# Layer 2's output turned by VectorE in 32x32 blocks instead of by TensorE, and both loops written out

## The edit

Layer 2's output is no longer turned by TensorE. VectorE transposes acc_a straight out of PSUM, and y_b2 from SBUF, within 32x32 blocks, into `out_t`; a block then holds 32 features of a token in a row, so the store moves runs of 32 floats (128 bytes), in eight transfers a tile instead of one. VectorE waits for the stores of the tile before, and second_product waits for VectorE's transpose of acc_a instead of ScalarE's copy. The three slots of layer 2 now rotate by the count of pairs, since no turn takes one. The hardware loops of both layers are written out as straight code.

```diff
-        out_t = sb("out_t", [P, BLOCKS, D])
+        out_t = sb("out_t", [P, TOK + TOK // 2])
...
         def second_product(pe, s, layer, i, c):
...
-            if r == 0 and t > 0:
+            if r == 0 and s.earlier and i * BATCH + t > 0:
+                pe.wait_ge(out_ready, tiles(i, t, 2) - 1)
+            elif r == 0 and i * BATCH + t > 0:
                 pe.wait_ge(s.y_a_ready, tiles(i, t))
...
         def take_last_output(act, i, t):
             act.wait_ge(s2.g_free, pairs(i, G_BUFS + PAIRS * (t + 1)))
-            act.wait_ge(s2.y_free, tiles(i, t + 1))
+            if i * BATCH + t > 0:
+                act.wait_ge(out_ready, tiles(i, t, 2))
             act.activation(y_b2[0:DB, :], acc_b[DB:P, 0:HALF], ACT.Copy).then_inc(s2.y_b_lo_ready, 1)
             act.activation(y_b2[DB:P, :], acc_b[0:DB, HALF:TOK], ACT.Copy).then_inc(s2.y_b_lo_ready, 1)
-            act.activation(y_a[:], acc_a[:], ACT.Copy).then_inc(s2.y_a_ready, 1)
+
+        def wait_stored(eng, i, t):
+
+            n = i * BATCH + t - 1
+            eng.wait_ge(out_stored[n % BATCH], 16 * STORES * (n // BATCH + 1))
+
+        def turn_output_a(dve, i, t):
+            dve.wait_ge(s2.g_free, pairs(i, G_BUFS + PAIRS * (t + 1)))
+            if i * BATCH + t > 0:
+                wait_stored(dve, i, t)
+            dve.transpose(out_t[:, 0:TOK], acc_a[:]).then_inc(out_ready, 1)
+
+        def turn_output_b(dve, i, t):
+            dve.wait_ge(s2.y_b_ready, tiles(i, t + 1))
+            dve.transpose(out_t[:, TOK:TOK + HALF], y_b2[:]).then_inc(out_ready, 1)
...
-            with eng.Fori(0, LOOPED) as i:
-                for c in range(1, IT_PAIRS + 1):
-                    step1(i, c)
-            for i in range(LOOPED, ITERS - 1):
+            for i in range(ITERS - 1):
                 for c in range(1, IT_PAIRS + 1):
                     step1(i, c)
...
-            with eng.Fori(0, ITERS - 1) as i:
+            for i in range(ITERS):
                 for c in range(1, IT_PAIRS + 1):
                     step2(i, c)
-            for c in range(1, IT_PAIRS + 1):
-                step2(ITERS - 1, c)
...
+        def slot2(i, c):
+            return (slot1[PAIRS - 1] + 1 + i * IT_PAIRS + c) % 3
...
-                sp.wait_ge(out_taken, tiles(i, t + 2))
-                dst = out[t, bass.ds(i * TOK, TOK), :].rearrange("(q p) d -> p q d", p=P)
-                sp.dma_start(dst, out_t[:]).then_inc(s2.stored, 16)
-                sp.wait_ge(s2.stored, tiles(i, t + 1, 16))
-                sp.sem_inc(out_free, 1)
...
+                rows = out[t, bass.ds(i * TOK, TOK), :]
+                sp.wait_ge(out_ready, tiles(i, t + 1, 2) - 1)
+                for q in range(BLOCKS):
+                    n = slice(q * SQUARE, (q + 1) * SQUARE)
+                    sp.dma_start(rows[:, n].rearrange("(j p) d -> p j d", p=SQUARE),
+                                 out_t[n, 0:TOK].rearrange("p (j d) -> p j d", d=SQUARE)).then_inc(out_stored[t], 16)
+                sp.wait_ge(out_ready, tiles(i, t + 1, 2))
+                for h in range(2):
+                    for q in range(DB // SQUARE):
+                        n = slice(h * DB + q * SQUARE, h * DB + (q + 1) * SQUARE)
+                        d = slice(P + q * SQUARE, P + (q + 1) * SQUARE)
+                        sp.dma_start(rows[h * HALF:(h + 1) * HALF, d].rearrange("(j p) d -> p j d", p=SQUARE),
+                                     out_t[n, TOK:TOK + HALF].rearrange("p (j d) -> p j d", d=SQUARE)
+                                     ).then_inc(out_stored[t], 16)
...
         def pe_layer2(pe):
...
-                    first_product(pe, s2, layers[1], slot2, before2, i, c + LEAD, out_taken,
-                                  tiles(i, t + 1))
+                    first_product2(pe, i, c + LEAD)
                 if c >= 0 and pair_exists(i, c):
                     second_product(pe, s2, layers[1], i, c)
-                t, k = body(c)
-                if c >= 1 and k == PAIRS:
-                    turn_output(pe, i, t)
...
         def dve_layer2(dve):
...
                 if c >= 1 and k == PAIRS:
+                    turn_output_a(dve, i, t)
                     take_last_output_b(dve, i, t)
...
                     g_hi_on_dve(dve, s2, i, c + LEAD)
+                if c >= 1 and k == PAIRS:
+                    turn_output_b(dve, i, t)
```

More of the change, by code:

```diff
@@ L154, in mixed_ffn_kernel @@
         mix_step = sem("mix_step")
-        out_turned = sem("out_turned")
-        out_taken = sem("out_taken")
-        out_free = sem("out_free")
+        out_ready = sem("out_ready")
+        out_stored = [sem(f"out_stored{t}") for t in range(BATCH)]
         stage_loaded = [sem(f"stage_loaded{s}") for s in range(6)]
@@ L162, in mixed_ffn_kernel @@
         TAKES = 6
+        SQUARE = 32
+        STORES = 8
         def weight_pieces(layer, scale_in, scale_out):
@@ L215, in tiles @@
         def tiles(i, c, per=1):
-            assert c * per >= 1
+            assert (i * BATCH + c) * per >= 1
             return i * (BATCH * per) + c * per
@@ L236, in slot_plan, with first_part @@
             return slot, before
-        def first_part(pe, layer, slot, r, b, terms):
+        def first_part(pe, layer, n, r, b, terms):
             for half in range(2):
                 f = slice((2 * r + half) * P, (2 * r + half + 1) * P)
-                dst = slots[slot[r]][:, half * TOK:(half + 1) * TOK]
+                dst = slots[n][:, half * TOK:(half + 1) * TOK]
                 if "hi" in terms:
@@ L263, in first_product, with wait_input @@
                     pe.wait_ge(s.g_ready, pairs(i, c - back + 1))
-                elif s.earlier:
-                    pe.wait_ge(s.earlier.g_ready, ALL_PAIRS + c - back + 1)
+            wait_input(pe, s, i, c)
+            first_part(pe, layer, slot[r], r, t % 2, ("hi", "lo", "b")).then_inc(s.h_ready, 1)
+        def wait_input(pe, s, i, c):
+            r, t = c % PAIRS, c // PAIRS
             if r == 0:
@@ L269, in first_product, with first_product2 @@
                 pe.wait_ge(s.xb_lo, tiles(i, t + 1))
-            first_part(pe, layer, slot, r, t % 2, ("hi", "lo", "b")).then_inc(s.h_ready, 1)
+        def first_product2(pe, i, c):
+            if i * IT_PAIRS + c < 3:
+                pe.wait_ge(s1.g_ready, ALL_PAIRS + c - 2)
+            else:
+                pe.wait_ge(s2.g_ready, pairs(i, c - 2))
+            wait_input(pe, s2, i, c)
+            first_part(pe, layers[1], slot2(i, c), c % PAIRS, c // PAIRS % 2,
+                       ("hi", "lo", "b")).then_inc(s2.h_ready, 1)
         def second_product(pe, s, layer, i, c):
             r, t = c % PAIRS, c // PAIRS
-            if r == 0 and t > 0:
+            if r == 0 and s.earlier and i * BATCH + t > 0:
+                pe.wait_ge(out_ready, tiles(i, t, 2) - 1)
+            elif r == 0 and i * BATCH + t > 0:
                 pe.wait_ge(s.y_a_ready, tiles(i, t))
@@ L301, in second_product @@
             part_a(layer.out_a_hi, g_lo, last=True)
-            if r == 0 and t > 0:
+            if r == 0 and i * BATCH + t > 0:
                 pe.wait_ge(s.y_b_ready, tiles(i, t))
@@ L446, in mixed_ffn_kernel @@
         slot1, before1 = slot_plan(LEAD + 1)
-        slot2, before2 = slot_plan(LEAD, 1)
-        assert slot2[0] == (slot1[PAIRS - 1] + 1) % 3
+        def slot2(i, c):
+            return (slot1[PAIRS - 1] + 1 + i * IT_PAIRS + c) % 3
+        assert slot2(0, 0) == slot1[PAIRS - 3]
         mix_steps = {3: 3, 4: 3, 5: 2, 6: 2, 7: 3, 8: 1}
@@ L477, in pe_layer1 @@
             pe.wait_ge(w_lo, 1)
-            first_part(pe, layers[0], slot1, 0, 0, ("hi",))
-            first_part(pe, layers[0], slot1, 1, 0, ("hi",))
+            first_part(pe, layers[0], slot1[0], 0, 0, ("hi",))
+            first_part(pe, layers[0], slot1[1], 1, 0, ("hi",))
             pe.wait_ge(s1.x_lo, 1)
-            first_part(pe, layers[0], slot1, 0, 0, ("lo",))
+            first_part(pe, layers[0], slot1[0], 0, 0, ("lo",))
             pe.wait_ge(s1.x_hi, 2)
@@ L484, in pe_layer1 @@
             pe.wait_ge(w_lo, FIRST_PIECES)
-            first_part(pe, layers[0], slot1, 0, 0, ("b",)).then_inc(s1.h_ready, 1)
-            first_part(pe, layers[0], slot1, 1, 0, ("lo", "b")).then_inc(s1.h_ready, 1)
+            first_part(pe, layers[0], slot1[0], 0, 0, ("b",)).then_inc(s1.h_ready, 1)
+            first_part(pe, layers[0], slot1[1], 1, 0, ("lo", "b")).then_inc(s1.h_ready, 1)
             pe.sem_inc(s1.g_free, G_BUFS)
@@ L854, in sp_layer2 @@
             load_mid(sp, 0, 2)
-            sp.sem_inc(out_free, 1)
-            sp.sem_inc(s2.y_free, 1)
             def tile(i, t):
@@ L860, in tile @@
                     load_mid(sp, i, t + 3)
-                sp.wait_ge(out_taken, tiles(i, t + 2))
-                dst = out[t, bass.ds(i * TOK, TOK), :].rearrange("(q p) d -> p q d", p=P)
-                sp.dma_start(dst, out_t[:]).then_inc(s2.stored, 16)
-                sp.wait_ge(s2.stored, tiles(i, t + 1, 16))
-                sp.sem_inc(out_free, 1)
```

(16 more changed lines are left out.)

## What the kernel has to compute

```
x: (4, 4096, 192) float32; weight: (8, 7); w_in (192, 2048), w_out (2048, 192) for each layer
w  = softmax of weight over its 7 taps
x  = causal 7-tap sum of x along the sequence, weighted per head (24 channels a head)
h  = x @ w_in1;  x = (h * cos(h)) @ w_out1
h  = x @ w_in2;  y = where(h > 0, h, exp(min(h, 0)) - 1) @ w_out2
```

## The kernel as it stood

| | |
|---|---|
| time, median of 3 | 2417.27 us |
| profiled execution: time, span | 2417.38 us, 2415.3 us |
| TensorE (PE) busy | 2384.1 us (99%), granted clock 0.999 of full speed |
| VectorE (DVE) busy | 1581.0 us (65%), 4 tenths in the slices of layer 2 |
| ScalarE (ACT) busy | 1620.3 us (67%), 5 tenths in layer 2 |
| GpSimd (POOL) busy | 1346.3 us (56%) |
| chain that ended last | PE 91%, POOL 4%, issue 3%, ACT 1%, DVE 1% |

### Profiler output for the unedited kernel

How to read it: one execution, slowest core, us unless ns; L and a number is a source line. 1 busy time by engine, 2 the same in 40 slices (tenths; PEclk the granted TensorE clock), 3 DMA queues, 4 the chain that set the end, 5 groups by cost and what they waited for, 6 DMA issues and landing times.

```text
span 2415.3 us, 31332 instructions
## 1 busy us (share of the span) xinstructions
PE 2384.1 (99%) x10624; PEld 1958.7 (81%) x10624; DVE 1581.0 (65%) x1877; ACT 1620.3 (67%) x1971; POOL 1346.3 (56%) x595
## 2 busy tenths in 40 slices
PE   6999999999999999999999999999999999999999
PEld 4888888888888888878788888888888888888887
DVE  7888888888888888888764444444444444444443
ACT  6788878788888787887865555555555555555554
POOL 2555555555555555556565555555555555555554
PEclk9999999999999999999999999999999999999999
DMA  3100000000000000111111010110110110101100
GB/s 88 31 16 30 24 22 30 15 30 30 15 30 21 25 30 24 40 42 33 53 35 39 25 35 26 33 39 26 33 39 26 33 37 22 39 26 33 39 14 13
DMA packets 84445, 75.08 MB, mean 31 GB/s; under 512 B 26032, under 2 KB 62896, under 8 KB 84400
## 3 DMA queue, kind: packets, MB, share of 16 engines
q1 hardware_dynamic: 83856, 74.37, 10.1%
q10 hardware_dynamic: 544, 0.13, 0.0%
HBM read 45.12 MB, written 29.36 MB: 31 GB/s over the span
## 4 chain that ended last, share of the span: by engine, by line
PE 91%; POOL 4%; issue 3%; ACT 1%; DVE 1%; DMA 0%; ACTq 0%; POOLq 0%; PEld 0%; DVEq 0%
PE acc_a L284 27%; PE acc_b L290 18%; PE slot L246 9%; PE slot L247 9%; PE slot L251 9%; PE slot L249 9%; PE slot L252 9%; POOL g_lo L401 3%; PE slot L469 1%; PE slot L882 1%; ACT phase L572 0%; ACT phase L581 0%; PE slot L885 0%; DVE mixed L636 0%; POOL xa_lo L338 0%
## 5 line engine op out<-in xcount | busy, mean ns | idle before, releaser
L401 POOL TENSOR_TENSOR g_lo<-g,g_hi 128x1024 fp32r<-128x1024 f32 x512 | 1248.6, 2439 | 1058.6 <-DVE g_hi L389 894.0
L947 DVE SCALAR_TENSOR_TENSOR g<-phase,slot 128x1024 f32<-128x1024 f32 x256 | 312.6, 1221 | 613.8 <-ACT phase L918 595.8
L916 ACT ACTIVATE phase<-slot 128x1024 f32<-128x1024 f32 x256 | 263.4, 1029 | 495.7 <-PE slot L252 495.7
L707 DVE TENSOR_TENSOR g<-phase,slot 128x1024 f32<-128x1024 f32 x256 | 311.8, 1218 | 165.1 <-ACT phase L589 165.1
L572 ACT ACTIVATE phase<-slot 128x1024 f32<-128x1024 f32 x256 | 263.5, 1029 | 220.9 <-PE slot L252 220.0
L246 PE MATMUL slot<-xa_hi,in_a_hi 128*128 128x512 f32 x1024 | 403.0, 394 | 5.0 <-DVE g L707 4.0
L247 PE MATMUL slot<-xa_hi,in_a_lo 128*128 128x512 f32 x1024 | 399.9, 390 | 0.0
L251 PE MATMUL slot<-xb,in_b_hi 128*128 128x512 f32 x1024 | 399.0, 390 | 0.0
L249 PE MATMUL slot<-xa_lo,in_a_hi 128*128 128x512 f32 x1024 | 398.8, 390 | 0.0
L252 PE MATMUL slot<-xb,in_b_lo 128*128 128x512 f32 x1024 | 398.6, 389 | 0.0
L696 DVE SCALAR_TENSOR_TENSOR phase<-phase,slot 128x1024 f32<-128x1024 f32 x256 | 310.3, 1212 | 25.8 <-ACT phase L572 25.7
(11 more groups left out here) (89 smaller groups left out, 2431.7 us busy)
## 6 DMA issues: line engine op xcount, KB each, us to landing
x_raw<-mid SPq DMA_DIRECT2D x64, 256.0 KB, 2.8
out<-out_t SPq DMA_DIRECT2D x32, 384.0 KB, 2.6
x_raw<-in_x SPq DMA_DIRECT2D x32, 256.0 KB, 2.8
mid<-y_a SPq DMA_DIRECT2D x32, 256.0 KB, 2.1
mid<-y_b SPq DMA_DIRECT2D x32, 256.0 KB, 2.2
x_t<-mid SPq DMA_DIRECT2D x64, 128.0 KB, 3.2
x_raw<-in_x SPq DMA_DIRECT2D x62, 64.0 KB, 2.5
stage<-in_moe_w_out SPq DMA_DIRECT2D x4, 512.0 KB, 4.1
```

The costliest lines, as they stand in the source:

```text
L401: pool.tensor_tensor(g_lo[:, c % G_BUFS, :], g[:, c % 2, :], g_hi[:, c % G_BUFS, :].bitcast(F32), ALU.subtract).then_inc(s.g_lo_ready, 1)
L707: dve.tensor_tensor(g[:, c % 2, :], phase[:, n, :], slots[n][:], ALU.mult).then_inc(s1.g_ready, 1)
L947: dve.scalar_tensor_tensor(g[:, (c + LEAD) % 2, :], phase[:, n, :], 1.0, slots[n][:], ALU.subtract, ALU.max).then_inc(s2.g_ready, 1)
```

## A guess before measuring

TensorE was taken to bound the kernel where the change acts. From 2417.3 us, minus 21.4 for the transposes taken off TensorE, plus 4 for a longer end, gave 2399.9, called 2400 us, range 2395 to 2405.

## Measured

About level: a run takes 0.16% more time than it did.

The changed kernel took 2420.49 us (median of 20 runs; 2419.32 to 2422.84), the kernel before 2416.86 us (20 runs beside it): ratio 1.0016, 95% interval 1.0009 to 1.0022. The forecast was 2400 us, clearly faster; it came out 0.16% slower, and outside the range.

What follows compares the result with a forecast made beforehand.

Steps and rivals of the forecast that it cites:

- The removed work: Layer 2, TensorE: taking out a tile's six output transposes saves 0.69 us at each of 31 tiles, 21.4 us in all.
- so TensorE should not wait: Layer 2, VectorE: draining acc_a takes about 0.86 us, within the 2.27 us of the first product that follows.
- the copies that left ScalarE: Layer 2, ScalarE: the output copies taken off it were not on the path that TensorE bounds; no gain counted.
- Writing the loops out should do nothing: Both layers' loops: straight code gains 0 us, since looped and straight tiles show the same 4.53 us step.
- The tail: Kernel's end, after TensorE's last matmul starts: 4 us longer, with 3,072 small packets taking 8.9 us from about 2410.
- the saved second drain: Kernel's end: the last tile's output no longer needs a second drain, which saves 1.5 to 2 us.
- The one way to a slower kernel: Layer 2's stores: over 188 ns a packet they outlast a tile's 36 us; at 210 ns about 2510 us; chance slower 0.05.

## Afterwards

### Why the prediction was wrong

**The main cause.** The change was to take the output's six transposes out of TensorE's stream, and it did: 0.69 us at each of 31 tile boundaries, about 21 us. But it gave the draining of acc_a, which TensorE needs before it can start the next tile's sums, to VectorE, at a place in VectorE's program behind three other instructions. At the boundary at 1411 us the tile's second products were done at 1411.52, while VectorE's transpose of acc_a began at 1413.78; TensorE, which had first-product work until 1413.62, started again at 1414.55, 0.93 us late, and its first pair after that was slower too. Together that cost 37.37 - 36.27 = 1.10 us a tile, 34 us in all, more than the transposes had cost. Moving the same transpose and the adds from acc_b ahead of those three instructions, nothing else, brought the kernel from 2420.49 to 2387.52 us and the tile to 36.27 us. Moving away only one of the three, the sum of layer 2's next input (0.68 us), halved the wait (36.85 us a tile, 2406.46 us); giving the drain back to ScalarE removed it as well (2389.39 us). The order on VectorE is thus shown to be the cause.

**The removed work: right.** The price of a turn, that is of the six transposes of one tile on TensorE, was read as the difference of a step with and one without it, 0.69 us. It is confirmed: without a wait a tile is 36.27 us against 36.96 before.

**That VectorE has the drain of acc_a done within the next first product, 2.27 us, "so TensorE should not wait": the step that failed.** The length was right enough (0.86 us estimated, 0.71 measured). What failed is the start: the prediction set only the drain's length against the 2.27 us, and put what stands ahead of the drain on VectorE at nothing, without a reason. VectorE is busy only 4 tenths of layer 2, but its idle time lies elsewhere in the pair: ScalarE's second function releases its next work at 1411.44, 0.08 us before the second products are done, and it then works through three instructions on end. What counted was this queue ahead of the drain, 2.34 us, and not the busy share. In the kernel before, ScalarE drained acc_a and was done 0.66 us before TensorE wanted it; the copies that left ScalarE were indeed not on the path, but this margin went with them. The Trainium skill, "PSUM — Partial Sum Buffer", section "Engine vs sequencer instructions", says that VectorE's queue is strictly first in, first out; the trace agrees, with the second products done 2.26 us before the transpose starts and the three earlier instructions on VectorE in that time.

**"Writing the loops out should do nothing": wrong by 7 us.** The kernel before with only its loops written out took 2409.47 us, 7.2 us less. The prediction's ground was that a step takes 4.53 us inside the loop and in straight code, and that no tile is longer at the loop's jump. For layer 2 that is so (36.96 us a tile in both). In layer 1 every looped tile, not one in four, was about 0.3 us longer (37.3 against 37.0 us when written out). A comparison within the kernel before could not show it: five straight tiles of its layer 1 take 38.06 us, as they do in the changed kernel, so something else bounds them. In the looped tiles TensorE's weight load waited for GpSimd's low part (9.3 us in 25 waits from 130 to 960 us; 0.3 us in 2 waits in the changed kernel), and GpSimd was late there from its start: it began 0.16 us after the cast that it waits for, against 0.08 us in straight code and in layer 2's loop. VectorE followed: its scalar_tensor_tensors on the input average 697 ns in the loop and 664 ns in straight code in that stretch, but only those that begin beside GpSimd's subtraction are longer, and they end about 0.55 us after it in both (0.28 us for 256 columns). That GpSimd's late start costs the 0.3 us a tile is read from the traces, and no run changes it alone; why GpSimd starts later in that loop stays open. The Trainium skill, "Runtime: NRT & Kernel Launch", section "Instruction fetch mechanics", says that a taken branch breaks the sequential prefetch of instructions and, if its target is not at hand, stalls the engine until it is fetched. TensorE's pace shows no such stall at a jump: layer 1's looped tiles are all 37.2 to 37.4 us.

**The tail: wrong by 4 us.** The time from the start of TensorE's last second product to the end was forecast to grow by 4 us, and went from 7.25 to 7.0 us. The forecast's own terms (stores from 2410, 8.9 us of packets, landing 2 us later, so 2420.9 against an end at 2415.3) give 5.6 us; the saved second drain is already in the start at 2410. The term that was too large is the price of a 128-byte packet, taken from the queue's mean of 46.5 ns, over packets that are mostly larger: from the first store's issue at 2413.88 to the end at 2419.5 are 5.6 us, not 10.9. With twice the packets (169,360 against 83,856) the queue's share of the engines' time rose only from 10.1% to 11.6% of the span, and the first four stores of a tile leave while the second part is still being added. The one way to a slower kernel that the prediction named, small stores that outlast a tile and hold acc_a, did not occur: with all of them in place a tile is 36.27 us once the drain is in time.

**The sum.** Transposes taken out of TensorE -21.4 us, wait for the drain +34.1 us (31 x 1.10), loops -7.2 us, tail -0.2 us: +5.3 us. The profiled spans differ by 4.2 us and the medians by 3.6 us. The gain was not lost in the stores or in the block transposes; the new wait took more than it, and the loops' gain hid part of that.

### What to carry to other kernels

When a buffer that the bottleneck waits for is to be drained by another engine, read the timeline at that moment and add up what stands ahead of the drain in that engine's program; the engine's busy share says nothing about it. Put the instruction that frees the bottleneck first, and the work whose result is wanted steps later behind it: here the same instructions in another order were worth 33 us of 2420. Where a change does two things, price each in each stage; a loop that costs nothing in one layer cost 0.3 us a tile in the other.

### What the runs showed of the hardware

VectorE's 32x32 block transpose of 128x512 float32 took 0.71 us out of PSUM and 0.71 us out of SBUF, and 0.44 us for 256 columns, about as long as an add of 256 columns on 64 partitions (0.43). Storing a tile's output in runs of 128 bytes (3,072 a tile) cost no time in the steady state: the kernel with ScalarE's drain has all of them and runs its tiles at TensorE's pace of 36.27 us. At the end it shows: from the issue of the last four small stores to the end are 2419.5 - 2415.86 = 3.6 us, from that of the one large store before 2415.3 - 2412.39 = 2.9 us. The shorter way to the first store made up for it.

A scalar_tensor_tensor of VectorE of 128x512 that began while GpSimd's subtraction ran ended about 0.55 us after that subtraction, whether it had begun 0.44 us before its end (layer 1's loop, 995 ns in all) or 0.37 us (straight code, 918 ns); one that met no work of GpSimd took 740 ns in both.
